# Pairing two head groups in one round of a chunked delta-rule attention that feeds an expert FFN

## What was changed

- A round takes one chunk of each of two head groups. The two chains of a round don't depend on each other, and all tiles of the chain (`rhs`, `z0`, `res`, `z`, `state`, banks 6 and 7) are held once per chain. The chain spreads over the whole round, both halves interleaved. A new DVE step `without_first` subtracts the first solution from the right side, in place of POOL's `diagonal` (L892).
- After every round one tile of 128 tokens is complete, and it is turned in the next round (rounds 1 to 18). The gate logits of six blocks are computed in the attention rounds, too.
- Early products start at round 4, six tiles a round, 120 in attention and 24 in the routing stage. They cover blocks 0 to 2: half experts 0 to 3 are passed over twice (block 0 first, blocks 1 and 2 at the end), so there are 20 passes over weights in place of 16. A tile is laid down in pieces of three and six matmuls, one of the six whole. `h_out` holds three tiles.
- `first_x` is a 32x32-block transpose on DVE in place of PE and ACT. Four of six small DVE operations of the norms go to POOL.
- Fillers: 32 a round in rounds -1 to 3.
- The sums of experts go to `x_sum` (cleared at the start of the routing stage) and `x_last` (cleared near its end).

```diff
-FIRST_TURN, FIRST_UP = 4, 6
+EARLY_FROM = 4
+UPS = 6
+BUSY = 4
...
+def early_passes(half_experts):
+    alone = [(hn, (0,)) for hn in range(4)]
+    both = [(hn, (0, 1)) for hn in range(4, half_experts)]
+    later = [(hn, (1, 2)) for hn in range(4)]
+    return alone + both + later
+
+def slots(p):
+    items = [None] * 8
+    if EARLY_FROM <= p < 24:
+        for k, at in enumerate((0, 1, 2, 3, 5, 7)):
+            items[at] = ("up", UPS * (p - EARLY_FROM) + k)
+    if 1 <= p <= 18:
+        items[4] = ("turn", p - 1)
+    if p % 3 == 1 and 4 <= p <= 19:
+        items[6] = ("logit", (p - 4) // 3)
+    if p % 3 == 2 and 5 <= p <= 20:
+        items[6] = ("flip", (p - 5) // 3)
+    return items
...
+            def place(p, a):
+                return p // NCH, p % NCH, 2 * (p % NSLOT) + a, 2 * p + a
...
+                        head, rest = range(0, 3), range(3, 9)
+                        level(level_y, 1, 0, 1)
+                        early(0, head)
+                        chain(key_state, 0)
+                        level(level_x, 1, 0, 1)
+                        gram(0)
+                        early(0, rest)
+                        level(level_y, 2, 0, 1)
+                        chain(solve, 0)
+                        chain(key_state, 1)
+                        level(level_x, 2, 0)
+                        early(1, head)
+                        level(level_x, 2, 1)
+                        early(1, rest)
+                        level(level_y, 3, 0, 1)
+                        chain(solve, 1)
+                        early(2, head)
+                        level(level_x, 3, 0, 1)
+                        chain(product, 0)
+                        level(level_y, 4, 0)
+                        early(2, rest)
+                        level(level_y, 4, 1)
+                        gram(1)
+                        chain(product, 1)
+                        level(level_x, 4, 0, 1)
+                        early(3, head)
+                        chain(correct, 0)
+                        level(level_y, 5, 0)
+                        early(3, rest)
+                        level(level_y, 5, 1)
+                        chain(correct, 1)
+                        level(level_x, 5, 0)
+                        early(4)
+                        level(level_x, 5, 1)
+                        early(5)
+                        chain(outputs, 0)
+                        level(level_y, 6, 0, 1)
+                        early(7, head)
+                        early(6)
+                        level(level_x, 6, 0, 1)
+                        chain(outputs, 1)
+                        early(7, rest)
...
+                    def first_x(p, a):
+                        _, _, c, j = place(p, a)
+                        dve.wait_ge(pool_xt, 2 * j + 2)
+                        dve.transpose(x[:, c, :, :].rearrange("p u t -> p (u t)"),
+                                      xt[:, c, :, :].rearrange("p u t -> p (u t)")).then_inc(dve_x1, 1)
...
+                    def without_first(p, a):
+                        j = place(p, a)[3]
+                        dve.wait_ge(act_z0, j + 1)
+                        dve.wait_ge(dve_rl, j + 1)
+                        dve.tensor_tensor(rhs[:, a, :, :], rhs[:, a, :, :], b_values(a), ALU.subtract).then_inc(dve_rz, 1)
...
+                pool.memset(x_sum[:, :, :], 0.0)
...
-                pool.memset(x_tok[:, :, :], 0.0).then_inc(pool_zero, 1)
+                pool.memset(x_last[:, :, :], 0.0).then_inc(pool_zero, 1)
```

More of the change, by code:

```diff
@@ new lines, in logit_products @@
+                    def logit_products(b, to):
+                        pe.wait_ge(dve_t, TT * (b + 1))
+                        pe.wait_ge(dve_gate, 2)
+                        for n, (a, c) in enumerate(PARTS):
+                            for kc in range(KC):
+                                m = pe.matmul(bank[0:E, to, 0:TB], gate_hl[:, a, kc, :],
+                                              x_early[:, c, kc, b * TB:(b + 1) * TB], start=n + kc == 0,
+                                              stop=n == len(PARTS) - 1 and kc == KC - 1)
+                        m.then_inc(pe_lt, 1)
@@ L676, in identities @@
+                        early(6)
+                        levels(6, 0)
+                        levels(6, 1)
+                        chain(attended, 0)
+                        early(7)
                     def identities():
@@ new lines, in body, with early, levels, prep @@
+                    def body(p):
+                        late, ser, dbl, pre, nrm = pair(p - 1), pair(p), pair(p + 1), pair(p + 2), pair(p + 3)
+                        def early(at):
+                            item = slots(p)[at]
+                            if item is not None and item[0] == "turn":
+                                turned_low(item[1], BE + at % 2)
+                            if item is not None and item[0] == "logit":
+                                logits_out(item[1], BE + at % 2)
+                        def levels(lev, *streams):
+                            for a in streams:
+                                if dbl is not None:
+                                    level(dbl, a, lev)
+                        def prep(what, a, *more):
@@ new lines, in body @@
+                        levels(1, 0, 1)
+                        if late is not None:
+                            new_state(late, 1)
+                        chain(right_side, 0)
+                        prep(grams, 0, 0)
+                        levels(2, 0, 1)
+                        chain(right_side, 1)
+                        if nrm is not None:
+                            squares(nrm)
+                        levels(3, 0, 1)
+                        chain(without_first, 0)
+                        prep(grams, 0, 1)
@@ new lines, in body @@
+                        early(4)
+                        levels(6, 0, 1)
+                        if nrm is not None:
+                            norm_inverse(nrm)
+                        prep(first_x, 0)
+                        chain(new_state, 0)
+                        early(6)
+                        prep(first_x, 1)
+                    for p in BODIES:
+                        if p == -1:
+                            dve.wait_ge(act_id, 1)
+                        if p == EARLY_FROM - 1:
+                            gate_split()
+                        body(p)
@@ L1033, in _ @@
                     load_w2(hn)
[L1034 to L1036 removed]
+                    for unit in LOADED:
+                        if unit[0] == hn:
+                            load_h(*unit)
                 for b in range(NB):
```

1060 lines of the change are left out of this document (513 added, 547 removed).

## What the kernel has to compute

```python
# stage 1, for every batch and head, a recurrence over S
y[t]  = q[t] @ state
state = state + beta[t] * outer(k_n[t], v[t] - k_n[t] @ state)
# stage 2, eight experts (384 -> 1024 -> 384), every token goes through all of them
P = exp(x @ w_gate - max)
for _ in range(8): P /= rowsum(P); P /= colsum(P); P *= N / E
out = sum_e P[:, e] * (relu(x @ w1[e]) @ w2[e])
# stage 3
h = x @ w_in ; y = (h * sigmoid(1.702 * h)) @ w_out        # 384 -> 2048 -> 384
```

## Baseline

| | |
|---|---|
| median of three runs | 2540.35 us (2540.01 to 2541.59) |
| the profiled execution | 2545.07 us, its span 2543.3 us |
| PE busy | 2470.5 us, 97% of the span |
| DVE, POOL, ACT busy | 1022.6, 839.5, 665.3 us |
| mean granted TensorE clock | 0.992 |

### Its profile

One profiled execution on the slowest core, in us unless ns is written; L12 is line 12 of the kernel. 1 busy time (PEld: TensorE's weight loads), 2 busy tenths in 40 slices (PEclk: granted clock), 3 DMA queues, 4 the chain that ended last, 5 costly groups with the idle time before them and its releaser, 6 DMA issues.

```text
span 2543.3 us, 42207 instructions
## 1 busy us (share of the span) xinstructions
PE 2470.5 (97%) x17923; PEld 2365.2 (93%) x17923; DVE 1022.6 (40%) x2181; ACT 665.3 (26%) x1457; POOL 839.5 (33%) x754
## 2 busy tenths in 40 slices
PE   5889999999899999999999999999999999999999
PEld 4778787888699999999999999999999999999999
DVE  4776656664453333333333333333333333323332
ACT  3344444444321111111111111111111123222222
POOL 4555555553141320232123023212311332443432
PEclk8999999999999999999999999999999999999999
DMA  2112333322220110010011001101100110000001
GB/s 79 45 58 89 109 106 109 106 86 96 69 81 26 50 50 25 26 50 26 26 50 50 25 26 50 40 29 33 51 26 25 50 50 1 26 13 13 13 20 56
DMA packets 96379, 124.59 MB, mean 49 GB/s; under 512 B 5184, under 2 KB 82240, under 8 KB 96192
## 3 DMA queue, kind: packets, MB, share of 16 engines
q1 hardware_dynamic: 96192, 121.90, 14.5%
HBM read 91.99 MB, written 29.88 MB: 48 GB/s over the span
## 4 chain that ended last, share of the span: by engine, by line
PE 73%; DVE 1%; ACT 0%; DMA 0%; issue 0%; SPq 0%; ACTq 0%; DVEq 0%
PE bank L1234 39%; PE bank L1205 32%; PE bank L181 1%; PE bank L1135 1%; PE bank L1181 0%; DVE colsum L1421 0%; DMA w_raw<-in_moe_w 0%; DVE h_raw L1339 0%; DVE x_rest L1345 0%; DVE route L1426 0%; ACT x_rest L1261 0%; PE bank L1121 0%; PE bank L1241 0%; ACT h_out L191 0%; DVE route L1414 0%
## 5 line engine op out<-in xcount | busy, mean ns | idle before, releaser
L1234 PE MATMUL bank<-w_hl,h_hl 128*128 128x384 f32 x5760 | 1019.7, 334 | 0.0
L1234 PEld LDWEIGHTS bank<-w_hl,h_hl 128*128 128x128 f32 x5760 | 1000.6, 188 | 0.0
L1205 PE MATMUL bank<-x_rest,w_hl 128*128 128x384 f32 x4320 | 784.9, 338 | 2.5 <-DVE h_hl L1361 1.9
L1205 PEld LDWEIGHTS bank<-x_rest,w_hl 128*128 128x128 f32 x4320 | 765.1, 188 | 3.1 <-DVE h_hl L1361 2.2
L1383 DVE SCALAR_TENSOR_TENSOR x_tok<-bank,route,x_tok 128x384 f32<-128x384 f32 x384 | 237.2, 618 | 517.6 <-PE bank L1234 517.6
L1291 ACT ACTIVATE h_hl<-bank 128x384 fp32r<-128x384 f32 x384 | 189.0, 492 | 967.7 <-PE bank L1205 967.7
L1085 POOL TENSOR_TENSOR h_hl<-h_raw,h_hl 128x384 fp32r<-128x384 f32 x128 | 126.1, 1017 | 934.0 <-ACT h_hl L1283 934.0
L1361 DVE SCALAR_TENSOR_TENSOR h_hl<-bank,h_hl 128x384 fp32r<-128x384 f32 x384 | 213.8, 558 | 434.2 <-ACT h_hl L1291 434.1
L181 PE MATMUL bank<-x_first,w_hl 128*128 128x384 f32 x1152 | 283.1, 364 | 0.5 <-ACT h_out L191 0.5
L1107 POOL TENSOR_TENSOR h_hl<-h_raw,h_hl 128x384 fp32r<-128x384 f32 x128 | 129.6, 1018 | 296.5 <-ACT h_hl L1301 296.5
L181 PEld LDWEIGHTS bank<-x_first,w_hl 128*128 128x128 f32 x1152 | 188.8, 192 | 11.5 <-issue 10.3
(11 more groups left out here) (116 smaller groups left out, 1853.9 us busy)
## 6 DMA issues: line engine op xcount, KB each, us to landing
w_raw<-in_moe_w SPq DMA_DIRECT2D x48, 768.0 KB, 5.0
h_early<-h_out SPq DMA_DIRECT2D x128, 192.0 KB, 1.9
h_raw<-h_early SPq DMA_DIRECT2D x32, 768.0 KB, 5.6
kq_t<-in_kq_rows SPq DMA_DIRECT2D x48, 256.0 KB, 3.1
kv<-in_kv_cols SPq DMA_DIRECT2D x24, 384.0 KB, 3.9
out<-x_tok SPq DMA_DIRECT2D x8, 576.0 KB, 3.0
w_raw<-in_moe_w_in SPq DMA_DIRECT2D x4, 768.0 KB, 4.6
w_raw<-in_moe_w_out SPq DMA_DIRECT2D x4, 768.0 KB, 4.5
```

What stands on the lines that cost most here:

```text
L1205: m = pe.matmul(bank[:, f, 0:TB], w1_hl[hn % 2][:, a, kc, f * P:(f + 1) * P], x_at(c, kc, b * TB, TB), start=n + kc == 0, stop=n == len(PA ...
L1234: m = pe.matmul(bank[:, 4 + t, 0:DM], h_hl[:, s % 2, a, f, t * P:(t + 1) * P], w2_hl[hn % 2][:, c, f, :], start=n + f == 0, stop=n == len( ...
```

## Measured

Faster: a run takes 3.0% less time than it did.

| | changed kernel | kernel before, on the same chip |
|---|---|---|
| median of the runs | 2464.06 us (2463.20 to 2465.25, 4 runs) | 2540.97 us (2540.01 to 2542.08, 4 runs) |
| ratio | 0.9698, 95% interval 0.9681 to 0.9714 | |
| the profiled execution | 2465.25 us, span 2463.5 us | |

77 us are gone where 55.6 were forecast. It is 2 us from the rival "Full rounds lose their last waits" (2462), but that is luck: the rival took its 23 us from the full rounds, and their sum came out as forecast.

The account below looks back on a forecast made before the run. PE, busy 97% of the span, was taken as the bound. An FFN start 26.8 us earlier, 25.1 less FFN work and 3.7 from clearing sum to -55.6: from 2540.35 to 2484.8 us, range 2456 to 2518.

Parts of the forecast that it names:

- Full rounds lose their last waits: Rival, attention rounds 4 to 21: PE's idle and hidden stalls go, 24.9 us a round, 23 less, 2462 us; chance 0.16.
- the full rounds: Attention rounds 4 to 21, with early products: 26.2 us each, 471.6 for 18, plus 2 for waits on weights.

Follow-up runs that it names:

- a_load2: The changed kernel with the weights of the pass after next asked for two tiles ahead of a pass's end, not one: 2459.48 us, ratio 0.9686.

## Looking back

### What to carry to other kernels

A stage that comes out as forecast is not yet understood: cut it once more, since here 18 rounds of 26.3 were fifteen of 25.1 and three of 32. In a kernel whose engines follow written orders, walk each engine's program past every moved instruction and ask what it waits for there; taking away a wait of 4 us on PE gave 12, and the rest is as much as the clock that had fallen behind it can cost. And read a diff for lines that only move addresses: a 64-byte tile that nothing reads was worth 9 to 13 us.

### What the runs showed of the hardware

- The up products (128x384, fp32r operands) start every 0.1767 us (6.36 for 36) when both the moving `x` tile and the tiles from `h_hl` on, which they don't read, lie 64 bytes off a multiple of 128, and every 0.1733 us (6.24) when the tiles from `h_hl` on lie on one; with the moving tile alone on one it is 6.27.
- A DVE step on SBUF was held for the full length of POOL's clearing (7.89 us beside 5.88 + 2.02), though it is recorded as starting 0.02 us ahead; beside POOL's weight split the same step took 2.94 us when it started 0.02 us behind and 0.36 when 0.02 us ahead.
- A 32x32-block transpose of 128x512 f16 on DVE took 0.685 us.
- After a wait of 4.71 us on PE, four 128x64 level products took 0.40 us and not 0.28. In `a_load2` the mean granted clock of the 50 us around such a wait was 0.83; with the wait at 0.66 it was 1.00, though another wait of 2.4 us lay in them.
- Rounds 0 to 2 of the old kernel took 65.87 us at a mean granted clock of 0.91 and 65.87 at 1.00.
